# Corner products of block 0 moved behind the products with the state, the inverse stored matrix by matrix, and a new loop order for the products with v

### Which function is being tuned?

```
for t in range(S):
    y[:, :, t] = np.einsum('bhd,bhde->bhe', rt, state)
    Sa = np.einsum('bhde,bhe->bhd', state, at)
    state_decay = state * wt[:, :, None, :] - np.einsum('bhd,bhe->bhde', Sa, bt)
    state = state_decay + np.einsum('bhd,bhe->bhde', vt, kt)
x = y as [3072, 320]
x = (sigmoid(x @ w_gate) * (x @ w_val)) @ w_out              # inner size 1536
h = x @ w_in;  out = (h * sigmoid(1.702 * h)) @ w_out2       # inner size 2048
```

### Which lines change?

- `xt` was stored as [row, matrix] in the free dimension and is now [matrix, row]: the transposes write it through a rearranged view, and the products that take a matrix of it read neighbouring elements.
- `half1(0)` and `half2(0)` move from slot -1 to slot 0, behind the products with the state; `corners(0)` and `join(0)` move to the head of slot 0 on VectorE, with the reciprocal for chunk 5 (`invert_w`) between them, which was in slot -1.
- In slot -1 VectorE does the two transposes of the halves and the scaling of k and b (`scale_kb`) behind the mask of `lkt`, where they were ahead of it.
- The negations into `lc` in the slots before 0 were all on VectorE; now ScalarE does those of chunks 2 and 3 and half of those of chunks 0 and 1.
- The products with v have `z` as the outermost loop, where `j` was.

```diff
@@ half1, half2 (tensor)
-                             xt[b_rows(i), (m + 1) % 2, 0:HC, q], start=True, stop=True)
+                             xt[b_rows(i), (m + 1) % 2, q, 0:HC], start=True, stop=True)
...
-                    ins = mm(ps[upper, HALF2, q * HC:(q + 1) * HC], corner[b_rows(i), q], xt[b_rows(i), m % 2, HC:, q], start=True, stop=True)
+                    ins = mm(ps[upper, HALF2, q * HC:(q + 1) * HC], corner[b_rows(i), q], xt[b_rows(i), m % 2, q, HC:], start=True, stop=True)
@@ tensor, in the loop over slots
-                for j in range(J):
-                    for z in range(Z):
+                for z in range(Z):
+                    for j in range(J):
                         for i in range(B):
                             mm(ps[b_rows(i), X0 + z, j * HW:j * HW + D], lk[k_rows(i), z, i // 2 * J + j], vn[k_rows(i), i // 2, apart(2 * j + z)],
...
             contract(late(here(c, 0)))
+            if c == 0:
+                half1(0)
+                half2(0)
             if real(c):
...
-                        ins = mm(ps[b_rows(i), X0, apart(h) * HW:apart(h) * HW + D], xt[b_rows(i), c // G % 2, :, c % G * H + h], head(p_nat[b_rows(i)], h),
+                        ins = mm(ps[b_rows(i), X0, apart(h) * HW:apart(h) * HW + D], xt[b_rows(i), c // G % 2, c % G * H + h], head(p_nat[b_rows(i)], h),
...
-            if c < 0:
-                half1(halved(c))
...
-            if c >= 0:
-                half1(halved(c))
-            else:
-                half2(halved(c))
...
-            if c >= 0:
-                half2(halved(c))
@@ scalar
-            if real(ca) and c >= 0:
+            if real(ca):
...
-                for i in range(B):
+                for i in range(B if ca >= G else B // 2):
@@ vector
+        def by_row(m):
+            return xt[:, m % 2].rearrange("p q t -> p t q")
...
         def negate(n):
-            upto(dve, turned, n // G)
+            if n == 0:
+                dve.wait_ge(later_made, 1)
             dve.wait_ge(lkb_out, n + 1)
-            at0 = n % G * H
-            for i in range(B):
+            for i in range(B // 2, B):
...
-            ins.then_inc(lc_out, 1)
+            ins.then_inc(lc_rest, 1)
@@ turn_halves, join
-                vec.transpose(flat(xt[:, m % 2]), flat(ws[:, m % 2]))
-                vec.transpose(xt[:, (m + 1) % 2], ws[:, m % 2].rearrange("p t s -> p s t")).then_inc(half_turned, 1)
+                vec.transpose(by_row(m), ws[:, m % 2])
+                vec.transpose(by_row(m + 1), ws[:, m % 2].rearrange("p t s -> p s t")).then_inc(half_turned, 1)
...
-                x = xt[:, m % 2, HC:, 0:G * H].rearrange("p t q -> p q t")
+                x = xt[:, m % 2, 0:G * H, HC:]
@@ vector, in the loop over slots
-            if c > 0:
+            if c == 0:
+                corners(0)
+            if c >= 0:
                 invert_w(ca + 1)
+            if c == 0:
+                join(0)
...
-            scale_kb(ca + 1)
-            if c < 0:
+            if c != -1:
+                scale_kb(ca + 1)
+            if c < -1:
                 invert_w(ca + 2)
-                turn_halves(halved(c))
...
+            if 0 <= ca < G:
+                negate(ca)
+            if c == -1:
+                turn_halves(0)
+                scale_kb(ca + 1)
             if c >= 0:
-                turn_halves(halved(c))
                 turn_w(ca + 2)
-            else:
-                if real(ca):
-                    negate(ca)
-                corners(halved(c))
-                join(halved(c))
...
                 dve.wait_ge(lc_out, ca + 1)
+                if m == 0:
+                    dve.wait_ge(lc_rest, G)
...
-                vec.transpose(flat(xt[:, m % 2]), flat(ws[:, m % 2])).then_inc(xt_out, 1)
+                vec.transpose(by_row(m), ws[:, m % 2]).then_inc(xt_out, 1)
```

### Where does the old version spend its time?

The page is one execution under the profiler, slowest core; times in us unless marked ns, Lnnn a source line. Parts: engine busy times, 40 slices in busy tenths (PEclk is TensorE's granted clock), DMA queues, the critical chain, the costliest instruction groups (busy, mean ns, idle before and its releaser), DMA issues.

```text
span 1164.6 us, 40194 instructions
## 1 busy us (share of the span) xinstructions
PE 1083.5 (93%) x17452; PEld 902.3 (77%) x17452; DVE 577.0 (50%) x841; ACT 426.9 (37%) x722; POOL 499.6 (43%) x793
## 2 busy tenths in 40 slices
PE   3577789999999999999999999999999999999998
PEld 2466577777777777777777777777899999999997
DVE  8846557777545455546443323233444444444333
ACT  2134354554444344444432222233333333333332
POOL 3478896658476768575938100163210101010000
PEclk8568779999999999999999999999999999999999
DMA  6334436765776666666744444694201010100000
GB/s 101 57 66 78 82 76 179 212 199 146 201 185 165 165 169 180 163 175 180 188 130 140 142 154 141 221 325 162 77 1 50 1 50 0 50 0 23 0 23 23
DMA packets 207008, 136.19 MB, mean 117 GB/s; under 512 B 166016, under 2 KB 184192, under 8 KB 206848
## 3 DMA queue, kind: packets, MB, share of 16 engines
q1 hardware_dynamic: 194592, 126.33, 40.1%
q10 hardware_dynamic: 12256, 7.51, 2.5%
HBM read 107.61 MB, written 21.23 MB: 111 GB/s over the span
## 4 chain that ended last, share of the span: by engine, by line
PE 80%; DVE 6%; issue 4%; SPq 4%; ACT 2%; DMA 2%; POOL 1%; ACTq 0%; DVEq 0%; POOLq 0%
PE ps L458 6%; PE ps L447 5%; PE ps L1302 5%; PE ps L1301 5%; PE ps L1300 5%; PE ps L460 5%; PE ps L459 5%; PE ps L1320 4%; PE ps L1319 4%; PE ps L1321 4%; PE ps L504 3%; PE ps L506 2%; PE ps L505 2%; PE ps L462 2%; PE ps L461 2%
## 5 line engine op out<-in xcount | busy, mean ns | idle before, releaser
L188 POOL TENSOR_TENSOR ws<-ws,tmp 128x30 f32<-128x30 f32 (+4 forms) x330 | 196.0, 594 | 25.9
L185 POOL TENSOR_TENSOR tmp<-ws 128x30 f32<-128x30 f32 (+4 forms) x330 | 179.4, 544 | 23.8
L1137 POOL CAST x_a<-x_in 128x1536 f32 (+1 forms) x6 | 8.8, 1466 | 319.9 <-PE ps L1323 189.7
L458 PE MATMUL ps<-x_a,gv 128*128 128x512 f32 x288 | 125.4, 435 | 14.7 <-DVE pair L888 7.2
L1382 DVE TENSOR_TENSOR g<-pair,ps 128x512 f32<-128x512 f32 x96 | 66.0, 688 | 135.1 <-ACT pair L1361 135.1
L1302 PE MATMUL ps<-wo_hi,gv 128*128 128x320 f32 x384 | 118.8, 309 | 0.0
L1301 PE MATMUL ps<-wo_lo,gv 128*128 128x320 f32 x384 | 118.6, 309 | 0.0
L1300 PE MATMUL ps<-wo_hi,gv 128*128 128x320 f32 x384 | 118.3, 308 | 0.0
L460 PE MATMUL ps<-x_a,gv 128*128 128x512 f32 x288 | 113.3, 394 | 0.0
L459 PE MATMUL ps<-x_l,gv 128*128 128x512 f32 x288 | 113.2, 393 | 0.0
L1361 ACT ACTIVATE pair<-ps 128x512 f32<-128x512 f32 x96 | 57.5, 599 | 147.5 <-PE ps L1323 147.5
(11 more groups left out here) (146 smaller groups left out, 2301.8 us busy)
## 6 DMA issues: line engine op xcount, KB each, us to landing
gv<-gv_t SPq DMA_DIRECT2D x60, 768.0 KB, 5.3
wo<-wo_t SPq DMA_DIRECT2D x60, 320.0 KB, 3.1
gv_t<-gv SPq DMA_DIRECT2D x12, 768.0 KB, 4.1
winv_kb<-winv SPq DMA_DIRECT2D x120, 40.0 KB, 3.0
nat_w<-w_dram SPq DMA_DIRECT2D x96, 40.0 KB, 2.2
nat_v<-v_dram SPq DMA_DIRECT2D x192, 20.0 KB, 2.0
nat_r<-r_dram SPq DMA_DIRECT2D x192, 20.0 KB, 3.0
wo_t<-wo SPq DMA_DIRECT2D x12, 320.0 KB, 4.4
```

Of the source, the lines that this page charges most:

```text
L185: engine.tensor_tensor(tmp[:, 0:below, 0:j], ws[:, j + 1:C, j:j + 1].to_broadcast([T, below, j]), ws[:, j:j + 1, 0:j].to_broadcast([T, bel ...
L188: engine.tensor_tensor(ws[:, j + 1:C, 0:j], ws[:, j + 1:C, 0:j], tmp[:, 0:below, 0:j], ALU.add).then_inc(step, 1)
L458: mm(out, hi[:, cols], x_a[:, at0, m], start=m == 0, stop=False)
```

### How fast was the old version?

| what | value |
|---|---|
| time, median of 3 runs | 1168.54 us (1165.99 to 1170.22) |
| profiled execution, its time / its span | 1166.27 us / 1164.6 us |
| TensorE matmuls busy | 1083.5 us (93%) |
| TensorE weight loads busy | 902.3 us (77%) |
| VectorE / ScalarE / GpSimd busy | 577.0 (50%) / 426.9 (37%) / 499.6 us (43%) |
| chain that ended last | PE 80%, DVE 6%, issue 4%, SPq 4%, ACT 2%, DMA 2%, POOL 1% |

### Did it help?

Run time went down by 0.65%.

The changed kernel takes 1162.54 us (median of 10 runs, 1160.05 to 1166.85); the kernel before, in 10 runs beside it, 1169.99 us (1165.99 to 1175.52). The ratio is 0.9935, with a 95% interval from 0.9917 to 0.9952: faster by 0.65%, or 7.6 us of 1170.

What follows compares the result with a forecast made beforehand. The prediction took TensorE's own instructions to bound the steady slots, and a path through VectorE the prologue. From 1168.5 us it took 3 for the prologue and 6.5 for the steady slots: 1159 us, range 1154 to 1167.

Steps and rivals of the forecast that it cites:

- The new loop order of the products with v: Products with v, z order: counted as nothing in the forecast sum.
- The layout: Steady slots: contiguous weights shorten 64 products with the inverse from 1.12 to 0.79 us, 6.5 us in all.
- 0.33 us in each of about 20 slots: Steady slots: saving on 64 products with the inverse if their weight stride is the cause, 6.5 us in all.
- of about 23 us: Steady slots: claimed slot length, with TensorE busy without gaps.
- Block 0: Prologue: reordered work starts the product with the inverse near 61.5 instead of 65.03; 3 us counted.
- near 56: Prologue: when the v and state work could end, running while VectorE transposes; the 5.3 us corner section follows.
- near 61.5: Prologue: start of the product of the turned inverse with p, 65.03 before.
- ScalarE's copy of `wc`: Prologue: now behind a later scaling, may hold some of the earlier start; 3 us counted.
- the 5.35 us: Prologue before the change: work on v and state, after the corner products and ahead of the product with the inverse.
- The rival: Inverse product not shorter, eleven strided transposes each 0.65 us longer on the path to y: about 1175 us; slower 0.06.

### Why was the forecast right, and how its terms came out?

The forecast was 1159 us, from two gains: 3 us because block 0's first product with the inverse starts earlier, and 6.5 us because every later product with the inverse is shorter. Measured were 1162.54 against 1169.99 us, inside the forecast range of 1154 to 1167. The gain was 7.6 us where 9.5 were forecast.

**The main cause: two gains of about the same size.** With the new layout of the inverse alone the kernel was faster by 0.40% (interval 0.18 to 0.61%), or 4.7 us; with the new order of block 0's work alone by 0.37% (0.18 to 0.55%), or 4.3 us. The two ratios multiplied give 0.9923, and the whole change measured 0.9935 (0.9917 to 0.9952): the intervals leave room for the difference. The new loop order of the products with v, counted as nothing, measured a ratio of 1.0008 (0.9989 to 1.0027), with 64 of these products at 0.79 us before and after.

One term came out below its forecast (4.7 us for 6.5) and one above (4.3 for 3). Both forecasts lie inside the measured intervals, so neither is shown to be wrong, and that the two misses partly cancel in the sum is luck.

**The layout: the mechanism was right.** The forecast took the step of 32 elements between the weights as the reason why 64 products with the inverse took 1.12 us and 64 products with v 0.79. With neighbouring weights side by side they take 0.79 us, and one weight load fell from a median of 147 ns to 108. Interleaving the matrices showed where the cost begins: a step of two elements (8 bytes) left 0.79 us, a step of four (16 bytes) gave 1.17. This is what the Trainium skill says (SBUF — State Buffer, Door 1: The DMA port swizzle, on cachelines): lines of 16 bytes, of which two hits are enough for full bandwidth. The traces agree, with 108 ns per weight load at the step of two and 152 at the step of four. The same paragraph of the Trainium skill goes on to call 4 float32 the stride that is free; taken as a step of four elements, that is not so here (152 ns).

The term was "0.33 us in each of about 20 slots", 6.5 us; 4.7 (2.1 to 7.1) were measured. The 0.33 us is exact: neighbouring slots in the quiet stretch are 28.97 us apart instead of 29.34 (with the layout alone 29.00). The products take 1.12 us in 19 slots of the kernel before, 5 to 23, which gives 6.3 us. (The forecast's slots "of about 23 us" are not in the trace: they are 29.3 us apart in the quiet stretch, 26 to 27 in the last three and 20 to 21 in the first.)

In one pair of traces much of that is lost again. With the new layout alone the product with the inverse started 0.1 us ahead of the trace before in slot 4, but 1.5 us behind it in slot 5: the granted clock was still at half (0.50) from 165.4 to 169.0, where the trace before had the full clock from about 166. From slot 5 to slot 9 the layout made good 1.4 us, what four shorter products are worth (1.3). From the start of that product in slot 9 to its end in slot 23 it gained 0.8 us net, where fifteen products would be worth 5.0: there its trace holds a wait of 1.24 us for expert weights and pauses of 0.4 to 0.8 us that the trace before lacks. Whether such waits come because TensorE is earlier, or by chance, stays open.

**Block 0: the mechanism was right, the timing in part by luck.** The forecast had the products with v and state done near 56 and the product with the inverse starting near 61.5, and counted 3 us because ScalarE's copy of `wc` might hold some of it. Measured: the turn of the state ended at 56.2, after TensorE had waited 2.19 us for that very copy, and the product started at 61.81, 3.2 us earlier than the 65.03 before. The end near 56 came about by two errors that cancel: the 5.35 us read as work on v and state held a pause of 1.46 us in the trace before, which is absent here, and the wait for the copy took its place. With the new order alone the product started at 61.13, and slots 10 to 22 were still 3.5 to 3.7 us ahead; 1.3 us of that were left at the end of the profiled execution, while the runs gave 4.3 us (2.1 to 6.4).

Without the new order that gain was not there. With the corner products put back ahead of the products with v, while the reciprocal and the negations stayed out of VectorE's path, the product with the inverse started at 64.94, as late as before the change, and the kernel took 1166.26 against 1170.22 us (ratio 0.9956), no better than with the new layout alone (0.996). The new order lets 64 products with v and 64 with the state run during two transposes that TensorE otherwise waits for: 5.7 us of idle time before the first corner product in the kernel before. How much of the 3.2 us is this overlap is not separated: without the order, the corner products did start 1.2 us earlier, but two pauses of TensorE grew from 0.5 and 1.46 us to 2.0 each and took it back.

**The rival did not come about.** It had a product with the inverse that does not shorten, and strided transposes of 1.85 us, each on the path to y, and 1175 us, which leaves out the 3 us at the start. The product did shorten. The transposes became even longer than that (2.01 us instead of 1.20), eleven times, but VectorE is busy for half of the span, and the layout that brings them made the kernel faster.

### What carries over to other kernels?

Where many small products stand back to back, compare groups of the same shape: if one takes longer, look at the step between its stationary weights (the operand that is loaded into TensorE), and store them so that neighbours lie within 8 bytes of each other. Here that cost the engine that produces them 0.8 us per transpose, which it had to spare. Count only the slots that run at the full clock, and expect a part of such a gain to be lost to other waits. Where an engine waits at the start for a serial preparation, put work that does not need the preparation in front of what does: here the first product moved by 3.2 us, and this order alone made the kernel 4.3 us faster (2.1 to 6.4).

### What did the runs show of the hardware that was not expected?

- The cost of strided weights is a threshold, not a slope, at the four steps measured: 108, 108, 152 and 147 ns per load of 32x32 float32 weights at steps of 1, 2, 4 and 32 elements.
- It shows only at the full clock. In slot 0 of the kernels before and after the granted clock is 0.50 of full (1.2 GHz) while the 64 products with the inverse run, and they take 1.29 us with either layout; at the full clock (1.00) they take 1.12 and 0.79.
- Pauses of up to 2.6 us that the profile puts down to issue recur on TensorE in the first slots; at the same two places of the program they took 0.5 and 1.46 us in one kernel and 2.0 and 2.0 in another. The traces point to TensorE waiting for its own instructions. The page lists a queue that brings them:

```profile
q8 instruction: 128, 2.10, 0.8%
```

These are 128 transfers of 16 KB. In the trace before, two of them landed at 57.95 and 61.20, and the two pauses ended at 59.19 and 62.76. In all eight traces every such pause above 0.25 us, but one per trace, ends 1.2 to 1.9 us after such a transfer landed. They also fall at the same counts of TensorE's products (1231, 1864, 2370 and 3003 in all eight, about 127 or a multiple of it apart) whatever product stands there, in kernels with different orders. They sum to 19.6 us in the trace before and 16.0 in the trace after, and to 13.6 with the new order alone: as much as the gains in question. No run held them fixed, so how much of the gains goes through them is not shown.
